# Expert 0 of a routed layer: the order of the engines' work in the first pass of a loop

### What does this kernel compute?

```python
x = attention(q, k, v, sigmoid(f_logit))            # 3072 x 384
flat = (x @ w_gate).flatten()                       # 3072 x 8
for idx in np.argsort(-flat):                       # greedy, cap = 384 rows an expert
    tok, e = idx // 8, idx % 8
    if assigned[tok] < 0 and counts[e] < cap:
        assigned[tok] = e; counts[e] += 1
for e in range(8):
    out[mask_e] = relu(x[mask_e] @ w1[e]) @ w2[e]   # 384x1024, 1024x384
h = out @ w_in                                      # 384 x 2048
g = where(h > 0, h, exp(min(h, 0)) - 1)
return g @ w_out                                    # 2048 x 384
```

### What was edited?

It acts in expert 0 and just before it. GpSimd makes four rests of w_out before the tiles of the expert, and the rows stand earlier among them. ScalarE reads x right after the first of three casts of w2. VectorE makes the rests of expert 1 in another order. The last visits of expert 0 stand later in TensorE's list. keep_warm has 20, 5, 2 and 3 products where it had 16, 2, 2 and none, and its bank is declared with its full width. The search that begins in expert 0 compares `best` from SBUF and not from a copy in PSUM, and the turn of expert 1's rows has no wait for that comparison.

```diff
@@ order()
-    ("g01", 0): 8, ("g", 2): 9, ("g", 4): 10, ("o", 0): 11, ("o", 1): 12, ("o", 2): 13, ("o", 3): 14, ("o", 5): 15}
+    ("g01", 0): 8, ("g", 2): 9, ("g", 4): 10, ("o", 0): 11, ("g", 6): 12, ("g", 7): 13, ("g", 8): 14, ("g", 9): 15}
@@ gpsimd, expert()          (ROWS_AHEAD = 4)
                 for n in range(MH):
                     lower(k, n)
                     if start:
-                        lower_w_out(2 * n)
-                        lower_w_out(2 * n + 1)
+                        for row in range(ROWS_AHEAD + 2 * n, min(ROWS_AHEAD + 2 * n + 2, MI - 1)):
+                            lower_w_out(row)
...
+                    if start and m == 1:
+                        lower_w_out(MI - 1)
@@ gpsimd, before expert 0
             for n in range(EARLY_FIXED, FIXED):
                 lower_w_in(n)
+            for row in range(ROWS_AHEAD):
+                lower_w_out(row)
@@ scalar, before expert 0
-            for piece in range(PIECES):
-                raise_second(0, piece)
+            raise_second(0, 0)
             for m in range(KD):
                 read_x(0, m, o_ps[m])
+            for piece in range(1, PIECES):
+                raise_second(0, piece)
@@ tensor, turn_first_x() and turn_x()
-                keep_warm(16)
+                keep_warm(20)
                 for t in range(TT):
-                    if t:
-                        keep_warm(2)
+                    keep_warm((0, 5, 2)[t])
...
+                keep_warm(3)
...
-                    if k + 1 < experts - 1:
+                    if 1 < k < experts - 2:
                         pe.wait_ge(hit_ready, marks_till(k + 1, 2))
@@ vector, compare_halves()
-            def compare_halves():
-                then(v.tensor_copy(best_ps, best[:]))
+            def compare_halves(copied=True):
+                if copied:
+                    then(v.tensor_copy(best_ps, best[:]))
+                else:
+                    steps["now"] += 1
+                    dve.sem_inc(chain, 1)
                 for half in range(2):
-                    compare_first(..., best_ps).then_inc(hit_ready, 1)
+                    compare_first(..., best_ps if copied else None).then_inc(hit_ready, 1)
@@ vector, expert()
-                        compare_halves()
+                        compare_halves(not start)
                 dve.wait_ge(lo_made, k * NT + MH + (12 if start else 6 if last else 10))
+                if start:
+                    lower_first(k + 1, [0])
+                    x_lower_part(k + 1, 0, r_ps)
+                    lower_first(k + 1, range(1, PIECES))
+                    x_lower_part(k + 1, 1, r_ps)
+                    lower_second(k + 1, 0)
+                    x_lower_part(k + 1, 2, r_ps)
+                    lower_second(k + 1, 1)
+                    lower_second(k + 1, 2)
+                    return
                 lower_first(k + 1)
                 for m in range(KD):
                     x_lower_part(k + 1, m, r_ps)
                     lower_second(k + 1, m)
```

More of the change, by code:

```diff
@@ L933, in route_and_feed @@
         at_sixth = r_ps[:, 360:360 + tiles * 2 * TT].rearrange("p (t a) -> p t a", a=2 * TT)
-        m_ps = [ps(f"m_ps{i}", [P, cap]) for i in range(RING)]
+        m_ps = [ps(f"m_ps{i}", [P, cap]) for i in range(RING - 1)]
+        last_bank = ps("last_bank", [P, 512])
+        m_ps.append(last_bank[:, 0:cap])
         o_ps = [ps(f"o_ps{i}", [P, width]) for i in range(TT)]
@@ L986, in route_and_feed @@
         EARLY_FIXED = FIXED - 1
+        ROWS_AHEAD = 4
         def order(start, routing, last):
@@ L1316, in keep_warm @@
                 for _ in range(products):
-                    nc.tensor.matmul(m_ps[3][:], w_out_hi[:, 0, 0:P], w_out_hi[:, 1, :], start=True, stop=True)
+                    nc.tensor.matmul(last_bank[:, 0:cap], w_out_hi[:, 0, 0:P], w_out_hi[:, 1, :], start=True, stop=True)
             def turn_first_x():
@@ L1527, in x_lower_part, with lower_first @@
                 v.tensor_tensor(x_lo[:, m, :], bank[:, 0:cap], x_hi[:, m, :], ALU.subtract).then_inc(x_lower, 1)
-            def lower_first(k):
-                for piece in range(PIECES):
+            def lower_first(k, pieces=range(PIECES)):
+                for piece in pieces:
                     dve.wait_ge(w1_upper, k * PIECES + (piece + 1))
@@ L1554, in begin @@
                 begin_tiles(v, then, logits, consts, scan, slice(0, tiles), False)
-            def compare_halves():
-                then(v.tensor_copy(best_ps, best[:]))
+            def compare_halves(copied=True):
[4 more added lines that the diff above has]
+                    dve.sem_inc(chain, 1)
                 for half in range(2):
-                    compare_first(v, consts, scan, slice(half * tiles // 2, (half + 1) * tiles // 2), best_ps).then_inc(hit_ready, 1)
+                    compare_first(v, consts, scan, slice(half * tiles // 2, (half + 1) * tiles // 2), best_ps if copied else None).then_inc(hit_ready, 1)
             def search(r, slot, before_y=None, k=None, last=False):
```

### What did one profiled run look like?

How to read it: one execution, slowest core, us unless ns; L and a number is a source line. 1 busy time by engine, 2 the same in 40 slices (tenths; PEclk the granted TensorE clock), 3 DMA queues, 4 the chain that set the end, 5 groups by cost and what they waited for, 6 DMA issues and landing times.

```text
span 827.2 us, 17547 instructions
## 1 busy us (share of the span) xinstructions
PE 774.5 (94%) x5904; PEld 737.3 (89%) x5904; DVE 480.5 (58%) x1138; ACT 465.8 (56%) x980; POOL 531.1 (64%) x500
## 2 busy tenths in 40 slices
PE   3999996489999999999999999999999999999995
PEld 2888885388898999999999999999999999999995
DVE  6899997875685477347745773586366516330001
ACT  5777766052673267527742874377337735753653
POOL 8788883558676467646853785288528854954652
PEclk9999998579999999999999999999999999999998
DMA  6777692320140041004100410040004004100000
GB/s 196 211 211 206 199 337 94 117 75 1 43 140 1 29 154 30 2 29 153 30 2 29 154 29 11 20 164 20 30 4 170 10 30 152 30 2 30 1 1 29
DMA packets 33738, 65.66 MB, mean 79 GB/s; under 512 B 4560, under 2 KB 20944, under 8 KB 33280
## 3 DMA queue, kind: packets, MB, share of 16 engines
q1 hardware_dynamic: 27072, 50.36, 18.5%
q0 software_dynamic: 3136, 9.64, 3.6%
q10 hardware_dynamic: 3456, 4.72, 1.6%
HBM read 55.26 MB, written 9.44 MB: 78 GB/s over the span
## 4 chain that ended last, share of the span: by engine, by line
PE 87%; DVE 4%; POOL 3%; issue 2%; DMA 1%; ACT 1%; SPq 0%; DVEq 0%; POOLq 0%; ACTq 0%
PE o_ps L1449 8%; PE m_ps L1429 8%; PE o_ps L1451 8%; PE m_ps L1433 8%; PE m_ps L1437 8%; PE o_ps L1450 8%; PE m_ps L1371 4%; PE m_ps L1372 4%; PE m_ps L1369 4%; PE a_ps L635 3%; PE o_ps L1389 3%; PE y_ps L602 3%; PE o_ps L1391 3%; PE o_ps L1390 3%; PE xr_ps L578 2%
## 5 line engine op out<-in xcount | busy, mean ns | idle before, releaser
L1076 POOL TENSOR_TENSOR t_lo<-whole,t_hi 128x384 fp32r<-128x384 f32 x190 | 212.1, 1118 | 91.3 <-ACT t_hi L1157 89.5
L1104 POOL TENSOR_TENSOR whole<-whole,below 128x384 f32<-128x384 f32 x126 | 138.2, 1097 | 135.7 <-ACT below L1176 135.1
L1429 PE MATMUL m_ps<-y_hi,w_in_hi 128*128 128x384 f32 x384 | 133.6, 348 | 0.0
L1449 PE MATMUL o_ps<-w_out_hi,t_hi 128*128 128x384 f32 x378 | 130.5, 345 | 0.3 <-POOL t_lo L1076 0.2
L1433 PE MATMUL m_ps<-y_hi,w_in_low 128*128 128x384 f32 x384 | 129.5, 337 | 0.0
L1451 PE MATMUL o_ps<-w_out_hi,t_lo 128*128 128x384 f32 x378 | 127.6, 338 | 0.0
L1450 PE MATMUL o_ps<-w_out_low,t_hi 128*128 128x384 f32 x378 | 125.6, 332 | 0.0
L1172 ACT ACTIVATE whole<-m_ps 128x384 f32<-128x384 f32 x128 | 62.8, 490 | 84.9 <-PE m_ps L1437 83.4
L1156 ACT ACTIVATE whole<-m_ps 128x384 f32<-128x384 f32 x64 | 31.5, 492 | 122.2 <-PE m_ps L1369 116.8
L1437 PE MATMUL m_ps<-y_lo,w_in_hi 128*128 128x384 f32 x384 | 86.8, 338 | 0.0
L1176 ACT ACTIVATE below<-below 128x384 f32<-128x384 f32 x128 | 67.4, 527 | 16.8 <-ACT below L1173 0.8
(11 more groups left out here) (252 smaller groups left out, 1678.5 us busy)
## 6 DMA issues: line engine op xcount, KB each, us to landing
w_raw<-w SPq DMA_DIRECT2D x16, 1536.0 KB, 7.3
f_in<-f_t SPq DMA_DIRECT2D x48, 96.0 KB, 2.3
k_in<-k_t SPq DMA_DIRECT2D x48, 96.0 KB, 2.3
q_in<-q_t SPq DMA_DIRECT2D x48, 96.0 KB, 2.3
v_in<-v_rows SPq DMA_DIRECT2D x24, 192.0 KB, 2.6
x_scratch<-x_row ACTq DMA_DIRECT2D x24, 192.0 KB, 2.5
w_in_raw<-w_in SPq DMA_DIRECT2D x1, 3072.0 KB, 12.7
w_out_raw<-w_out SPq DMA_DIRECT2D x1, 3072.0 KB, 21.5
```

What stands on the lines that cost most here:

```text
L1076: nc.gpsimd.tensor_tensor(t_lo[n % RING][:], whole[n % 3][:], t_hi[n % RING][:], ALU.subtract).then_inc(lo_made, 1)
L1104: nc.gpsimd.tensor_tensor(tile[:], tile[:], below[m % 2][:], ALU.subtract).then_inc(g_made, 1)
L1429: ins = nc.tensor.matmul(bank[:], w_in_hi[:, t, cols], y_hi[:, t, :], start=(t == 0), stop=False)
L1449: nc.tensor.matmul(o_ps[t][:], hi[:, rows], w_out_hi[:, m, :], start=(m == 0), stop=False)
```

### How fast was the old version?

| what | value |
|---|---|
| median of 3 runs | 829.36 us (827.94 to 833.89) |
| the profiled execution, its time | 828.99 us |
| its span | 827.2 us |
| PE busy | 774.5 us (94%) |
| PEld busy | 737.3 us (89%) |
| POOL busy | 531.1 us (64%) |
| DVE busy | 480.5 us (58%) |
| ACT busy | 465.8 us (56%) |
| share of PE in the chain that ended last | 87% |
| mean granted TensorE clock | 0.971 |

### What happened to the run time?

The edit hardly moved the run time (-0.37%).

The change made the kernel faster by 0.4%: 826.84 us median of 22 runs (824.22 to 829.16) against 829.30 us (826.36 to 834.51) for the kernel before, a ratio of 0.9963 with a 95% interval of 0.9946 to 0.998. That is 3.1 us (0.0037 of 829.3 us, interval 1.7 to 4.5 us). Forecast were 821.8 us.

A forecast was written before the change was run, and what follows sets the result against it. TensorE was taken to bound the kernel, so its holes and half-clock stretches in and before expert 0 count. Terms of 3.0, 1.6 and 3.6 us sum to 8.2, less 0.6, giving 821.8 us, range 818.5 to 826.5.

The forecast's parts named there:

- First stage: Start of expert 0 to end of y: higher clock, earlier x and fewer GpSimd rests ahead let through 3.0 us.
- Visit 12: Late visit of expert 0: placed a step later, it loses most of its 1.92 us wait, worth 1.6 us.
- The 0.6 us that I took off: Deduction of 0.6 us for new short waits on t_lo, w1's load starting no more than 3 us earlier.
- The way to the other side: Holes only move, clock falls again in the first stage, later visits delay the gather, turns wait for rows: 831 us.
- Second x turn, wait: Second turn of x: its 1.94 us wait behind w2's rests is gone once x's rests stand before them.
- Second x turn, clock: Behind the second x turn: the clock of 0.50, about 3.4 us long, goes with the wait, worth 1.7 us.

The follow-up runs named there:

- first stage's edits alone: Kernel before plus only the new unread products, w_out rows ahead and x read between w2's casts; 825.97 us median, ratio 0.9964 to the kernel before.
- the other edits alone: Kernel before plus only the later visits, VectorE's new order, comparison from SBUF and x turn without its wait; 827.81 us median, ratio 0.9981.

### Why was the prediction wrong?

The forecast was 821.8 us, 7.6 us less than before, out of three terms: 3.0 us in the first stage of expert 0, 1.6 us at visit 12, 3.6 us at the second x turn (1.9 us of wait and 1.7 us of clock), less 0.6 us. Measured were 3.1 us (1.7 to 4.5 us). The times below are counted from one mark, the product with which TensorE lists expert 0's rows, as executions differ ahead of it; from there to the end the profiled pair is 4.8 us apart.

**The main cause: the waits that the sum took as gain, 1.6 us at visit 12 and 1.9 us at the second x turn, came back as other waits in front of expert 1. What the change gains is the lead that the first stage makes, 3.3 us at the end of expert 0's y, and a stretch of half clock that is gone, 1.7 us in that pair.** From the first visit behind y to the first visit of expert 1, with 1.7 us taken off for each stretch of half clock, the kernel before takes 52.7 us, the kernel with the first stage's edits alone 52.5 us and the whole change 53.0 us: the edits behind y shorten nothing there but the time at half clock. The ratios of the times do not divide the gain: it is 0.9964 (0.9936 to 0.9992) with the first stage's edits alone, 0.9981 (0.9953 to 1.001) with the other edits alone and 0.9963 with the whole change.

- First stage (forecast 3.0 us; right in the profiles). From the mark to the end of y the profile shows 37.3 us against 40.6. The clock holds from the first product on (0.34 us a matmul in place of 0.52), and GpSimd takes part in the limit, as forecast: with the unread products alone the wait for its last rest grew to 1.82 us and the lead was 1.4 us; with the rows ahead and the earlier reads of x alone it was 2.1 us.
- Visit 12 (forecast 1.6 us: the step that failed first). The wait fell from 1.92 to 0.40 us, but what expert 1 waits for does not start earlier by it. With all edits of the first stage and the old visits, the load of expert 1's w1 is issued 59.0 us after the mark; in the changed kernel it is 59.2 us. The search lists expert 1's rows at 67.1 and 67.0 us, and their last gather is issued at 79.95 and 79.66 us. TensorE merely arrives earlier at the first turn of those rows and waits 1.49 us for them: with the old visits the turn came at 83.4 us without a wait, with the new at 83.2 us. The 0.6 us that I took off were for waits on the rests of the tiles (t_lo), not for this one. The way to the other side that I named had such a wait for rows, by a gather that comes later; the wait came, the delay did not.
- Second x turn, wait (forecast 1.9 us: failed too). It fell to 0.83 us, and 0.61 us came new in front of expert 1's first product that needs the last x_hi, the rounded part of x. With VectorE's old order and old comparison in the changed kernel the first two turns waited 2.07 and 1.29 us, and expert 1's first visit still came at 96.0 us against 96.3. VectorE comes to the rests of w1 later with the change: they begin 85.4 us after the mark in the changed kernel, 83.7 us with the old order and comparison in it, and 83.2 us with the first stage's edits alone. So the rest of x that the second turn waits for begins only 1.0 us earlier than with those edits alone (87.3 against 88.2 us). Two things stand in front of the rests of w1. The operation of the search that makes `held` begins at 79.6 us in the changed kernel and began at 76.5 us with the first stage's edits alone (244.95 and 237.81 us in their profiles). And the comparison from SBUF runs 0.8 us longer (4.22 us in place of 3.42) and holds up the rest of GpSimd on which w1's rests wait (2.53 us in place of 1.01). The Trainium skill, "SBUF — State Buffer", section "Who interferes with whom", has it that a VectorE instruction with two SBUF inputs contends with a GpSimd instruction that reads SBUF; the trace agrees, as the comparison got its second SBUF input by this change and both grew as just said. Order and comparison were only undone together, so their shares are not shown.
- Second x turn, clock (forecast 1.7 us; the size is that of the profiled pair, the reason was wrong). I tied the half clock to the wait for x_lo and its end to VectorE's new order. With the old order back in the changed kernel the turns waited 2.07 and 1.29 us and the granted clock stayed at 1.00. With the old visits back in it, and nothing else, the clock fell behind the 1.92 us wait at visit 12 (0.89 and 0.94 of two stretches of 10 us). All four profiles with the old visits have one or two such stretches, behind visit 12 or behind the second x turn; the four with the later visits have none. It is not the same place each time: with the first stage's edits alone the clock was 1.00 behind that same 1.92 us wait and fell behind the second x turn (0.83). So it is the later visits, and not the order, with which the half clock goes. Why, stays open.

The runs have it likewise, if their two groups (about 4 us apart, for the time at which TensorE first reaches its higher speed) are kept apart. The means of the changed kernel's groups are 824.7 and 828.5 us. With the old visits put back they are 825.8 and 829.4 us, and with the first stage's edits alone 825.5 and 830.4 us. This is an estimate, as the groups are told apart by their times alone and the kernels ran in different series; by it the later visits are worth about 1 us, through the clock and not through the wait.

In the eight profiles the gain from the mark to the end is the lead at the end of y plus 1.7 us for each such stretch that before had and the other had not, within 0.8 us: whole change 3.3 + 1.7 against 4.8, the edits of the first stage alone 3.2 against 3.7, the other edits alone -0.1 + 1.7 against 1.3. The runs show 3.1 us where the pair shows 4.8, and the pair is likely to overstate: the profiled execution of the kernel before had a mean granted clock of 0.971, and of the 54 runs of that kernel made beside the experiments 24 had 0.976 or more and 18 had 0.971 or less. The runs at 0.976 or more had less half clock to lose; whether they lacked it in the first stage or behind y is not shown. So of the 3.0 us of the first stage, too, the runs may have less: with its edits alone the two groups lie 1.7 and 2.3 us below those of the kernel before in the same series (cut at 830 us; an estimate again).

The forecast's range ended at 826.5 us, 0.3 us below the median.

### What carries over to other kernels?

Before a wait on the main engine is booked as gain, follow the next wait behind it: if both hang on one chain (here search, load of w1, casts, gathers), only what moves the start of that chain counts. A stretch of lower clock that one profile shows is worth its time only as often as it comes, and it can come behind another wait than the one it was seen at; look for it in more than one execution before it enters a sum. Two profiles are compared from a mark behind all that the change does not touch. And where the times of a kernel fall into groups further apart than the change is worth, medians mix the groups: compare group with group.

### What did the runs show of the hardware that was not expected?

The time at which TensorE first reaches its higher speed differs by some 9 us between executions of the same program, worth 4 us: the mark stands at 161.2 to 162.2 us in five profiles and at 165.3 to 165.4 us in three, over kernels that are alike up to it but for the declared width of one bank, and the changed kernel's 22 times fall in two groups of 11, 4 us apart. The Trainium skill, "TensorE: Matmul & The Clock Gate", section "What's actually happening", says that the number of slow matmuls at the start varies from run to run of one kernel, as the hardware's measure of activity does not start with the kernel; the groups agree. Its figure for the spread of the transition, 500 ns either way, is far below the 9 us measured here. The distance of the groups, 4 us, is more than the change itself is worth.

Two small VectorE operations of the search grew several times longer in every profiled kernel with the later visits. VectorE's timeline of the changed kernel, and then of the one with the first stage alone:

```profile
239.31 2.57 DVE L88 TENSOR_TENSOR weighed<-logits,best 128x192 f32<-128x192 f32 x1
...
242.69 2.22 DVE L92 TENSOR_TENSOR first<-first,open_tok 128x24 f32<-128x24 f32 x1
```

```profile
235.26 0.36 DVE L88 TENSOR_TENSOR weighed<-logits,best 128x192 f32<-128x192 f32 x1
...
237.27 0.50 DVE L92 TENSOR_TENSOR first<-first,open_tok 128x24 f32<-128x24 f32 x1
```

In the four profiles with the later visits the two take 2.39 to 2.58 us and 2.22 to 2.23 us, in the four with the old visits 0.36 to 0.73 us and 0.18 to 0.50 us. The long ones lie on GpSimd's work at its tiles (239.66 to 241.65 us in the changed kernel); this is where the 3.1 us between 76.5 and 79.6 us go, as the operation between the two got shorter there (0.36 us in place of 1.20). In the kernel with the first stage alone the first of them ends about when GpSimd's work at a tile begins (235.62 and 235.60 us). Why it gets through in the one case and not in the other, though it starts 73.94 us after the mark in both, stays open.
